# Moving each unit's first-chunk attention work into the preceding unit of a fused linear-attention and two-MLP kernel

### What does this kernel compute?

```python
for t in range(S):
    kt, vt, rt = (k[:, :, t], v[:, :, t], r[:, :, t])
    cur = np.einsum('bhd,bhe->bhde', u[None] * kt, vt)
    y[:, :, t] = np.einsum('bhd,bhde->bhe', rt, state + cur)
    state = w[None, :, :, None] * state + np.einsum('bhd,bhe->bhde', kt, vt)
# x: (4, 768, 384)
h = np.maximum(x @ w_in, 0.0)                       # w_in: 384 x 1024
conv_out = sum(conv_w[k][None, None, :] * hp[:, k:k + S, :] for k in range(3))
x = h * (1.0 / (1.0 + np.exp(-conv_out))) @ w_out   # w_out: 1024 x 384
xn = (x - mu) / np.sqrt(var + 1e-06) * g_ln
x = x + np.maximum(xn @ w_ch1, 0.0) @ w_ch2         # 384 x 1536 x 384
```

### What does the change do?

The first chunk of a unit's list has its `scores`, `kv`, `mid`, `state`, `masked`, `decay` and `halfway` done in the preceding unit, beside the last chunk's `recalled` and `y`. `LATER` now holds these too, so that entry i means chunk i+1. Unit 0 gets the same entries for chunk 7. VectorE's list changes in three more ways: `scale` 0 stands before `conv` 0, `x_sum` 0 after `low` 5 in place of before `low` 3, and `gated` goes one tile ahead of `low`. On TensorE `xt` 0 goes one `mm2` tile later and `xt` 2 two tiles earlier. On GpSimd `ruk` is split into `rk` and `ruk`, with `kd` between them, and the third chunk's stand before `sums` 1.

```diff
 PE_FIRST
-    ... ("ffn2", 7), ("recalled", 6), ("y", 6), ("ffn1", 9), ("ffn1", 10),
+    ... ("ffn2", 7), ("recalled", 6), ("scores", 7), ("y", 6), ("kv", 7), ("ffn1", 9), ("ffn1", 10),
 PE_PLAN = [
-    ("mm1", 0), ("mm1", 1), ("mm1", 2), ("mm1", 3), ("scores", 0), ("kv", 0), ("mm1", 4), ("mm1", 5), ("mm2", 0),
-    ("mm1", 6), ("mm1", 7), ("mm2", 1), ("recalled", 0), ("scores", 1), ("y", 0), ("kv", 1), ("mm2", 2), ("xt", 0),
-    ("mm2", 3), ("mm2", 4), ("mm2", 5), ("mm2", 6, 7), ("recalled", 1), ("scores", 2), ("y", 1), ("kv", 2),
+    ("mm1", 0), ("mm1", 1), ("mm1", 2), ("mm1", 3), ("mm1", 4), ("mm1", 5), ("mm2", 0), ("mm1", 6), ("mm1", 7),
+    ("mm2", 1), ("recalled", 0), ("scores", 0), ("y", 0), ("kv", 0), ("mm2", 2), ("mm2", 3), ("xt", 0), ("mm2", 4),
+    ("mm2", 5), ("mm2", 6, 7), ("recalled", 1), ("scores", 1), ("y", 1), ("kv", 1), ("ffn1", 0), ("xt", 1),
...
-    ("ffn2", 8), ("recalled", 3), ("y", 3), ("ffn1", 9), ("ffn1", 10), ("ffn1", 11), ("xt", 3), ("ffn2", 9),
+    ("recalled", 3), ("scores", 3), ("y", 3), ("kv", 3), ("ffn1", 9), ("ffn1", 10), ("ffn1", 11), ("xt", 3),
 ACT_PLAN = [
-    ("relu", 0), ("decay", 0), ("relu", 1), ("sig", 0), ("relu", 2), ("sig", 1), ("relu", 3), ("hi", 0),
-    ("sig", 2), ("hi", 1), ("halfway", 0), ("relu", 4), ...
+    ("relu", 0), ("relu", 1), ("sig", 0), ("relu", 2), ("sig", 1), ("relu", 3), ("hi", 0), ("sig", 2), ("hi", 1),
+    ("relu", 4), ...
+    ("halfway", 2), ("fhi", 9), ("fhi", 10), ("fhi", 11), ("xh", 3), ("decay", 3), ("halfway", 3), ("table",)]
 DVE_PLAN = [
-    ("conv", 0), ("scale", 0), ("conv", 1), ("gated", 0), ("mid", 0), ("conv", 2), ("gated", 1), ("low", 0),
-    ("conv", 3), ("masked", 0), ("gated", 2), ("low", 1), ("conv", 4), ("gated", 3), ("state", 0), ("low", 2),
-    ("conv", 5), ("gated", 4), ("x_sum", 0), ("low", 3), ("conv", 6), ("mid", 1), ("low", 4), ("conv", 7),
-    ("gated", 5), ("state", 1), ("masked", 1), ("gated", 6), ("low", 5), ("gated", 7), ("low", 6), ("low", 7),
+    ("scale", 0), ("conv", 0), ("conv", 1), ("gated", 0), ("conv", 2), ("gated", 1), ("low", 0), ("conv", 3),
+    ("gated", 2), ("low", 1), ("conv", 4), ("gated", 3), ("low", 2), ("conv", 5), ("gated", 4), ("low", 3), ("conv", 6),
+    ("gated", 5), ("low", 4), ("conv", 7), ("gated", 6), ("low", 5), ("x_sum", 0), ("gated", 7), ("low", 6),
+    ("low", 7), ("mid", 0), ("x_low", 0), ("masked", 0), ("scale", 1), ("dots", 0), ("state", 0), ("x2_low", 0),
...
+    ("x_sum", 3), ("flow", 9), ("newton",), ("flow", 10), ("flow", 11), ("x_low", 3), ("mid", 3),
+    ("masked", 3), ("scaled", 0), ("state", 3), ("dots", 3), ("result", 0), ("scaled", 1), ("result", 1),
 POOL_PLAN = [
-    ("ruk", 0), ("kd", 0), ("cv", 0), ("ruk", 1), ("kd", 1), ("sums", 0), ("pad",), ("ruk", 2), ("cv", 1),
-    ("sums", 1), ("kd", 2), ("ruk", 3), ("cv", 2), ("kd", 3), ("cv", 3)]
+    ("rk", 0), ("kd", 0), ("ruk", 0), ("cv", 0), ("rk", 1), ("kd", 1), ("ruk", 1), ("sums", 0), ("pad",), ("cv", 1),
+    ("rk", 2), ("kd", 2), ("ruk", 2), ("sums", 1), ("cv", 2), ("rk", 3), ("kd", 3), ("ruk", 3), ("cv", 3)]
-LATER = {"scale": 1, "ruk": 1, "dots": 1, "cv": 1, "kd": 1, "loads": 2}
+LATER = {"scores": 1, "kv": 1, "masked": 1, "mid": 1, "state": 1, "decay": 1, "halfway": 1, "scale": 1, "rk": 1, "ruk": 1, "dots": 1, "cv": 1, "kd": 1, "loads": 2}
```

More of the change, by code:

```diff
@@ L105 @@
     ("square", 2), ("sum_hi", 1), ("fhi", 7), ("fhi", 8), ("w_hi", 9), ("fhi", 9), ("fhi", 10), ("root",),
-    ("fhi", 11), ("xh", 6)]
+    ("fhi", 11), ("xh", 6), ("decay", 7), ("halfway", 7)]
 ACT_PLAN = [
-    ("relu", 0), ("decay", 0), ("relu", 1), ("sig", 0), ("relu", 2), ("sig", 1), ("relu", 3), ("hi", 0),
[L109 to L115, removed]
+    ("relu", 0), ("relu", 1), ("sig", 0), ("relu", 2), ("sig", 1), ("relu", 3), ("hi", 0), ("sig", 2), ("hi", 1),
+    ("relu", 4), ("sig", 3), ("relu", 5), ("hi", 2), ("sig", 4), ("hi", 3), ("relu", 6), ("hi", 4), ("sig", 5),
+    ("relu", 7), ("sig", 6), ("hi", 5), ("sig", 7), ("decay", 0), ("hi", 6), ("hi", 7), ("xh", 0), ("halfway", 0),
+    ("x2_hi", 0), ("x2_hi", 1), ("x2_hi", 2), ("decay", 1), ("x2", 0), ("xh", 1), ("fhi", 0), ("x2", 1), ("fhi", 1),
+    ("x2", 2), ("halfway", 1), ("sum_hi", 0), ("fhi", 2), ("square", 0), ("square", 1), ("fhi", 3), ("fhi", 4),
+    ("square", 2), ("sum_hi", 1), ("fhi", 5), ("fhi", 6), ("root",), ("fhi", 7), ("decay", 2), ("fhi", 8), ("xh", 2),
+    ("halfway", 2), ("fhi", 9), ("fhi", 10), ("fhi", 11), ("xh", 3), ("decay", 3), ("halfway", 3), ("table",)]
 DVE_FIRST = [
@@ L129 @@
     ("flow", 4), ("mid", 6), ("off_mean", 2), ("flow", 5), ("w_low", 7), ("masked", 6), ("flow", 6), ("w_low", 8),
-    ("sum_low", 1), ("flow", 7), ("flow", 8), ("variance",), ("x_sum", 6), ("w_low", 9), ("flow", 9), ("scale", 7),
-    ("flow", 10), ("flow", 11), ("x_low", 6), ("dots", 7), ("newton",), ("scaled", 0), ("result", 0), ("state", 6),
-    ("scaled", 1), ("scaled", 2), ("result", 1), ("result", 2)]
+    ("sum_low", 1), ("flow", 7), ("scale", 7), ("state", 6), ("flow", 8), ("variance",), ("x_sum", 6), ("w_low", 9), ("flow", 9),
@@ L133 @@
+    ("flow", 10), ("flow", 11), ("x_low", 6), ("dots", 7), ("newton",), ("mid", 7), ("masked", 7),
+    ("scaled", 0), ("result", 0), ("state", 7), ("scaled", 1), ("scaled", 2), ("result", 1), ("result", 2)]
 DVE_PLAN = [
-    ("conv", 0), ("scale", 0), ("conv", 1), ("gated", 0), ("mid", 0), ("conv", 2), ("gated", 1), ("low", 0),
-    ("conv", 3), ("masked", 0), ("gated", 2), ("low", 1), ("conv", 4), ("gated", 3), ("state", 0), ("low", 2),
-    ("conv", 5), ("gated", 4), ("x_sum", 0), ("low", 3), ("conv", 6), ("mid", 1), ("low", 4), ("conv", 7),
@@ L142 @@
-    ("x_low", 2), ("masked", 3), ("x_sum", 3), ("flow", 9), ("newton",), ("flow", 10), ("flow", 11), ("x_low", 3),
-    ("scale", 3), ("state", 3), ("scaled", 0), ("dots", 3), ("result", 0), ("scaled", 1), ("result", 1),
+    ("scale", 0), ("conv", 0), ("conv", 1), ("gated", 0), ("conv", 2), ("gated", 1), ("low", 0), ("conv", 3),
+    ("gated", 2), ("low", 1), ("conv", 4), ("gated", 3), ("low", 2), ("conv", 5), ("gated", 4), ("low", 3), ("conv", 6),
+    ("gated", 5), ("low", 4), ("conv", 7), ("gated", 6), ("low", 5), ("x_sum", 0), ("gated", 7), ("low", 6),
@@ new lines @@
+    ("low", 7), ("mid", 0), ("x_low", 0), ("masked", 0), ("scale", 1), ("dots", 0), ("state", 0), ("x2_low", 0),
+    ("x2_low", 1), ("x2_low", 2), ("x_sum", 1), ("mid", 1), ("flow", 0), ("x_low", 1), ("masked", 1), ("dots", 1),
+    ("flow", 1), ("flow", 2), ("state", 1), ("sum_low", 0), ("dots", 2), ("off_mean", 0), ("off_mean", 1),
+    ("flow", 3), ("off_mean", 2), ("sum_low", 1), ("flow", 4), ("flow", 5), ("scale", 2), ("flow", 6),
+    ("variance",), ("x_sum", 2), ("flow", 7), ("mid", 2), ("flow", 8), ("x_low", 2), ("masked", 2), ("scale", 3), ("state", 2),
@@ L144 @@
+    ("x_sum", 3), ("flow", 9), ("newton",), ("flow", 10), ("flow", 11), ("x_low", 3), ("mid", 3),
+    ("masked", 3), ("scaled", 0), ("state", 3), ("dots", 3), ("result", 0), ("scaled", 1), ("result", 1),
     ("scaled", 2), ("result", 2)]
 POOL_FIRST = [
-    ("ruk", 0), ("kd", 0), ("ruk", 1), ("kd", 1), ("ruk", 2), ("kd", 2), ("ruk", 3), ("kd", 3), ("ruk", 4),
-    ("kd", 4), ("ruk", 5), ("cv", 4), ("cv", 5), ("sums", 0), ("ruk", 6), ("pad",), ("kd", 6), ("ruk", 7),
-    ("sums", 1), ("cv", 6), ("kd", 7), ("cv", 7)]
[4 rows of a table added]
@@ L1210, in pad, with rk_product @@
                     pads(u + 1)
-            def ruk(m):
+            def rk_product(m):
                 x = raw_n_of(m)
@@ L1216, in ruk @@
                 tt(x[:, 0, :], x[:, 0, :], x[:, 1, :], ALU.mult).then_inc(pool_rk, 1)
+            def ruk(m):
+                x = raw_n_of(m)
                 pool.wait_ge(pool_rk, m + 1)
@@ L1249, in sums @@
                 tt(row_sum[:, 0:n], o, c, ALU.add).then_inc(pool_sum, 1)
-            each_unit(POOL_PLAN, {"pad": pad, "ruk": ruk, "cv": cv, "kd": kd, "sums": sums}, POOL_FIRST)
+            each_unit(POOL_PLAN, {"pad": pad, "rk": rk_product, "ruk": ruk, "cv": cv, "kd": kd, "sums": sums}, POOL_FIRST)
 def kernel(r, k, v, w, u, moe_w_in, moe_conv_w, moe_w_out, moe2_g_ln, moe2_w_ch1, moe2_w_ch2):
```

### Where does the old version spend its time?

How to read it: one execution, slowest core, us unless ns; L and a number is a source line. 1 busy time by engine, 2 the same in 40 slices (tenths; PEclk the granted TensorE clock), 3 DMA queues, 4 the chain that set the end, 5 groups by cost and what they waited for, 6 DMA issues and landing times.

```text
span 614.0 us, 13030 instructions
## 1 busy us (share of the span) xinstructions
PE 599.3 (98%) x5356; PEld 540.5 (88%) x5356; DVE 397.0 (65%) x647; ACT 303.8 (49%) x654; POOL 136.3 (22%) x145
## 2 busy tenths in 40 slices
PE   8899999999999999999999999999999999999997
PEld 4688889998998998999988899989999899999996
DVE  5899987797453786544875538865457744386334
ACT  3888653395441664323855315743247533274421
POOL 5620163202412203601024122045100330000200
PEclk9999999999999999999999999999999999999999
DMA  8944140302212213021022122220210200010001
GB/s 263 316 167 172 31 155 2 106 16 77 76 37 77 84 43 98 11 76 46 2 77 76 37 77 84 66 88 0 77 44 2 77 2 1 1 45 1 1 1 44
DMA packets 14506, 40.74 MB, mean 66 GB/s; under 512 B 2160, under 2 KB 7408, under 8 KB 14448
## 3 DMA queue, kind: packets, MB, share of 16 engines
q1 hardware_dynamic: 14448, 39.91, 20.0%
HBM read 35.18 MB, written 4.72 MB: 65 GB/s over the span
## 4 chain that ended last, share of the span: by engine, by line
PE 82%; DVE 12%; issue 2%; ACT 2%; DMA 1%; SPq 0%; POOL 0%; DVEq 0%; ACTq 0%; POOLq 0%
PE att_hid L484 14%; PE att_hid L485 13%; PE att_hid L486 13%; PE acc L484 12%; PE acc L485 11%; PE acc L486 11%; DVE conv_sb L1113 2%; PE att_hid L584 2%; PE att_hid L558 2%; DVE ring_lo L1126 2%; PE sc_ps L504 1%; DVE conv_sb L1115 1%; DVE conv_sb L1121 1%; DMA const<-consts 1%; DVE w_lo L1016 1%
## 5 line engine op out<-in xcount | busy, mean ns | idle before, releaser
L484 PE MATMUL acc<-ring_hi,w_hi 128*128 128x440 f32 (+1 forms) x420 | 154.7, 368 | 4.6 <-ACT ring_hi L778 4.3
L486 PE MATMUL acc<-ring_hi,w_lo 128*128 128x440 f32 (+1 forms) x420 | 151.7, 361 | 0.0
L485 PE MATMUL acc<-ring_lo,w_hi 128*128 128x440 f32 (+1 forms) x420 | 151.5, 361 | 0.1
L1163 DVE SCALAR_TENSOR_TENSOR ring_lo<-att_hid,ring_hi 128x440 fp32r<-128x440 f32 (+1 forms) x84 | 51.2, 613 | 104.4 <-ACT ring_hi L852 103.8
L852 ACT ACTIVATE ring_hi<-att_hid 128x440 fp32r<-128x440 f32 (+1 forms) x84 | 44.7, 533 | 104.5 <-PE att_hid L486 104.5
L484 PE MATMUL att_hid<-x_hi,w_hi 128*128 128x440 f32 (+1 forms) x252 | 94.8, 376 | 0.6 <-DVE raw_n L1097 0.4
L485 PE MATMUL att_hid<-x_lo,w_hi 128*128 128x440 f32 (+1 forms) x252 | 91.6, 363 | 0.0
L486 PE MATMUL att_hid<-x_hi,w_lo 128*128 128x440 f32 (+1 forms) x252 | 91.1, 361 | 0.0
L484 PEld LDWEIGHTS acc<-ring_hi,w_hi 128*128 128x128 f32 x420 | 78.8, 188 | 12.5 <-ACT ring_hi L778 6.0
L486 PEld LDWEIGHTS acc<-ring_hi,w_lo 128*128 128x128 f32 x420 | 78.8, 188 | 5.3 <-issue 0.3
L485 PEld LDWEIGHTS acc<-ring_lo,w_hi 128*128 128x128 f32 x420 | 78.9, 188 | 4.4
(11 more groups left out here) (166 smaller groups left out, 957.9 us busy)
## 6 DMA issues: line engine op xcount, KB each, us to landing
raw_n<-rkv_n SPq DMA_DIRECT2D x22, 576.0 KB, 3.9
rk<-rk_t SPq DMA_DIRECT2D x22, 448.0 KB, 3.8
w_raw<-weights SPq DMA_DIRECT2D x10, 768.0 KB, 7.1
out<-x SPq DMA_DIRECT2D x18, 220.0 KB, 2.2
v_turned<-v_odd SPq DMA_DIRECT2D x18, 96.0 KB, 3.7
first_raw_n<-rkv_n SPq DMA_DIRECT2D x2, 576.0 KB, 12.6
first_rk<-rk_t SPq DMA_DIRECT2D x2, 448.0 KB, 9.2
out<-x SPq DMA_DIRECT2D x3, 218.0 KB, 2.1
```

The source lines that it names most:

```text
L484: mm(ps, lh, rh, start=start, stop=False)
L485: mm(ps, lh, rl, start=False, stop=False)
L486: return mm(ps, ll, rh, start=False, stop=stop)
L1163: stt(ring_lo[:, tile % RING, 0:n], hid[f % 2][:, 0:n], 0.0, f32_of(ring_hi[:, tile % RING, 0:n]), ALU.max, ALU.subtract).then_inc(dve_fl, 1)
```

### What were the times without the change?

| what | value |
|---|---|
| time, median of 3 | 616.0 us (615.27 to 616.23) |
| profiled execution | 615.94 us, span 614.0 us |
| PE busy | 599.3 us (98% of the span) |
| DVE busy | 397.0 us (65%) |
| ACT busy | 303.8 us (49%) |
| POOL busy | 136.3 us (22%) |
| granted TensorE clock | 1.00 |

### What happened to the run time?

The edit saved 1.7% of the run time.

The changed kernel takes 605.3 us (median of 6 runs, 604.37 to 606.83) against 615.94 us: 0.9829 of the time before, 95% interval 0.9819 to 0.984. In a later comparison it took 605.59 us against 615.75 us (0.9846, 0.9827 to 0.9865). So it is 10.2 to 10.6 us faster; the prediction was 609.0 us, 7.0 us faster, and its range ended at 607.3 us.

What follows compares the result with a forecast made beforehand. TensorE, busy in 98% of the span, bounds the kernel, so only its idle time and turns between large and small matmuls can be saved: 616.0 - 5.0 - 2.3 + 0.3 = 609.0 us, range 607.3 to 611.5.

Steps and rivals of the forecast that it cites:

- both of its mechanisms: TensorE's five waits for a gated tile's high part vanish, -5.0 us; merging lone small-matmul groups saves likeliest 2.3 us.
- TensorE's wait at tile 5: One wait per unit, five in all, for a gated tile's high part; expected to vanish, -5.0 us.
- Less work on VectorE as a part of the cause: Two `mid`, two `state`, two `masked` leave VectorE's list before `low` 7, helping that wait vanish; no size of its own.
- Merged groups: On TensorE two lone small-matmul groups, at least 2.14 us, become one of 2.00 us, five times: -1.3 to -3 us.
- 0.3 us of new small waits at a unit's end: Added 0.3 us, as `decay`, `mid`, `masked` and `state` now stand before or between the results there.
- the strongest way to the other side: Last stretch: next `scores` waits 1.6 us for the last chunk's `state` in five units, about 617 us; slower 0.05.
- the two known terms: TensorE's vanished waits, -5.0 us, and merged small-matmul groups, -1.3 to -3 us.

### Why was the prediction wrong?

The main cause of the gain is the order of work on VectorE, not the move of the first chunk's work: with only that order (and the places of one transposition and of two GpSimd products) changed, and no work moved between units, the kernel took 609.48 us against 615.75 us, 6.3 us of the 10.2 us that the full change gave in the same comparison. The GpSimd order alone gave nothing: put back in the changed kernel it left 605.83 us. The other 3.9 us came with the move, mostly by merging small matmuls: splitting one merged group per unit again cost 3.2 us. The forecast had the direction right, and both of its mechanisms are there; it was 3.6 us short, outside its range. Two steps failed. It left out a term of 1.3 us, and it mis-sized the term of the merged groups, 2.3 us in place of 3.2 us. The wait was 0.5 us too small and a cost of 0.3 us did not come.

- **TensorE's wait at tile 5 (for the high part of the sixth gated tile) would vanish, 5.0 us.** Right in mechanism and nearly in size. In the unit read, VectorE stood 2.44 us for the first chunk's y with the tiles' work behind it. The forecast counted two `low` and one `conv` there; the list has two `low`, two `conv`, a `mid` and then `gated` 5, from which the high part is made. With this sum later, and the transposition at a place that suits it, the kernel before became 5.2 us faster. The trace has 5.12 us in the five gaps and some 0.08 us more each for the restarted matmul, 5.5 us. What the forecast did not see is how narrow this is: with the transposition one tile earlier the kernel took 619.94 us, as it waited 1.9 us for the sum in each unit; one tile later it took 621.51 us, as the load behind it held up the next `kv` by up to 1.9 us. With the first chunk's work gone from between the tiles, VectorE has the sum ready in time for the early place, so the move makes the order safe.
- **Less work on VectorE as a part of the cause.** It acts on the same wait, but gives little time by itself. With that work moved away and VectorE's old order at the tiles, the gap at tile 5 was down from 1.01 to 0.10 us in the unit read, yet the kernel took 610.83 us: 5.4 us faster than before, of which the merged groups and the low parts (below) make up 4.5 us, and 5.5 us slower than the changed one. With only the sum left early VectorE stood 3.41 us for it and the kernel was 4.4 us slower than the changed one; most of that came out at the next group's `kv`, through `dots` and three products on GpSimd, and some at tile 6.
- **Merged groups, 1.3 to 3 us, likeliest 2.3 us.** Mis-sized: 3.2 us by the split. The step that failed is pricing a lone `recalled` and `y` by the row of `scores` and `kv`, 1.07 us, as a lower bound, when its own gap in the trace of the kernel before is 1.46 us. Two lone groups are 1.46 + 1.07 = 2.53 us against 2.00 us merged, and the return to large matmuls is 0.1 us more: 0.63 us in each of five units. Part of the 1.46 us is in the program: `y` right after `recalled` does all heads of one half and then of the other, and its matmuls start in pairs some 0.06 us apart; it takes 0.87 us to the next large matmul. With `scores` in between it takes the other branch, which does both halves of a head in turn, and in the kernel before lasts 308.24 - 307.79 = 0.45 us to the first `kv`. So merging also changed the order inside `y`. By an estimate from these rows that is the larger part: had the lone group cost what `scores` and `kv` alone do, 1.07 us, the saving would be 2.14 - 2.00 + 0.1 = 0.24 us a unit, and the other 0.39 us come from the order inside `y`. No run tried the two apart, so a lone `y` in the other order might have given most of this without the move.
- **A term left out: the low parts for the second MLP, 1.3 us.** The forecast let TensorE's idle time be one wait per unit, the one at tile 5; there was a second, too short to stand out in the list of waits. In the kernel before, `x2_low` 1 and 2 stood behind the sum of the second chunk's y on VectorE, and the first tile of that MLP had a gap of 0.14 to 0.19 us and a restart in each of five units. Putting that one entry back in the changed kernel took 607.28 us against 605.3 us, 1.3 us of it in the starts of the large matmuls. The change moves this entry, and I read past it. It is not the decay that the change puts behind the third high part on ScalarE: with that put back the kernel took 605.86 us, with no gap.
- **0.3 us of new small waits at a unit's end.** None is seen. Nor did the wait of the next `scores` for the last chunk's `state`, the strongest way to the other side: the groups of four in the last stretch take 2.00 us like all others.
- **The sum.** 5.5 + 3.2 + 1.3 = 10.0 us, against 10.2 and 10.6 us measured in two comparisons. The rest is below what these runs can tell; medians of the changed kernel differ by 0.3 us between the two. Beside it, the kernel with the order alone and the changed kernel differ in the starts of their large matmuls by 2.5 us at groups, 0.5 us at restarted matmuls and 0.5 us at transpositions, 3.5 us of the 3.9 us between their times; waits that no unit repeats take 1.0 us of this back in these two executions.
- **The range.** Its lower end allowed 8.7 us of gain, 0.7 us more than the two known terms at their most (5.0 and 3.0 us). That was too little room for a term not seen.

On the merged groups the Trainium skill, "TensorEngine Tiling (Array Packing)", section "Key Properties", says that changing the tiling mode drains TensorE. The trace of the changed kernel agrees in kind on the way in: the first small matmul starts 0.29 us after the last large one (302.02 - 301.73), where a transposition, which keeps the 128x128 tile, starts after 0.20 us (317.81 - 317.61 in the kernel with the late transposition). No run here shows that a drain, and not something else at the turn, takes these 0.1 us. On the way back the second large matmul starts 0.31 us after the first instead of 0.20 us, but the tile need not be the reason: behind the wait at tile 5, with no small matmul near, it starts 0.28 us after (315.83 - 315.55 in the kernel before).

### What carries over to other kernels?

On an engine that works a fixed list in order, look for the entry in front of which it stands and count what is queued behind it; moving that entry may be worth more than removing work, but check every later user of its result (here the tiles, a transposition, and a load that waits for the transposition), since the wait moves to whichever is asked for next. Price small matmuls by the gap between the large ones around them, group by group and each from its own row, since the waits of the page leave these turns out. And read every moved entry of a reordered list, also those that have nothing to do with what the change says it is for.

### What did the runs show that I had not expected?

Shortly after one wait of almost 2 us TensorE's granted clock fell for some microseconds, though the engine had been busy before the wait. In the kernel with the late transposition one wait at `kv` was 1.84 us (timeline):

```profile
155.17 0.57 PE L524 MATMUL sc_ps<-raw_n 64*48 64x48 f32 x32 [1.84 <-POOL raw_n L1229]
```

The windows behind it read (bounds, length, busy time with instructions of PE, PEld, DVE, ACT, POOL, granted clock, DMA share, GB/s):

```profile
156.30:158.00 1.70, 1.70 (x7) 1.53 (x6) 0.00 (x0) 0.00 (x0) 0.00 (x0) 0.50 0.09 19
158.00:160.00 2.00, 2.00 (x9) 1.78 (x8) 0.00 (x0) 0.45 (x2) 0.00 (x0) 0.58 0.00 0
160.00:162.00 2.00, 2.00 (x12) 1.80 (x11) 1.50 (x3) 1.41 (x5) 1.02 (x1) 1.00 0.65 182
```

The granted clock of 0.50 is the lower of its two levels, 1.2 GHz. A large matmul then starts every 0.36 us (156.83 - 156.47 by the timeline) instead of 0.20 us. This happened behind two of the five such waits in that kernel, and behind none of the five waits of 1.7 to 2.2 us at the transposition in the kernel that had it one tile after its old place, where the clock is 1.00 from 65 to 600 us. So a wait of this length can cost more than itself, but need not. In the changed kernel, whose repeated waits are all gone, the clock is 1.00 from 65 to 600 us.
